# Loads, VectorE's and ScalarE's order and one TensorE step, rearranged inside the turns of a windowed attention

## The chip, the cores and the metric

The kernel runs on one core of a Trainium2 chip, in float32. The metric is device time in microseconds (us), the median of several runs. A core has TensorE (PE: matmuls, and PEld: its weight loads), VectorE (DVE), ScalarE (ACT), GpSimd (POOL) and SyncE (SP), which here only issues DMA transfers. Each engine works through its own list of instructions in order and waits on semaphores; an instruction that waits holds everything behind it on that engine.

## The reference, cut to what matters

```python
# attention: B=2, H=8, S=768, D=64, n_global=8, n_local=96
scores = scale * q @ k.T                        # per batch and head
keep   = (key < n_global) | (0 <= row - key < n_local)
scores = where(keep, scores - slope[h] * dist, -1e9)
a      = exp(scores - max); a = a / (sum(a) + 1e-9)
x      = (a @ v)                                # -> 1536 tokens x 512
# mixture of 4 experts, gates p = domain_probs / (sum + 1e-9)
out    = sum_e p[:, e] * (relu(x @ w1[e]) @ w2[e])
# a gated block
y      = ((out @ W1) * (out @ W2) @ W3) @ W_OUT
```

## The kernel before, in words

The program has three parts on TensorE. First the product of W3 and W_OUT is made ("fold", steps of three matmuls of 128x512). Then comes the attention. Then the dense part (experts and gated block), which takes most of the time. Every float32 product of fold and dense part is three matmuls of a high and a low part.

**Attention in turns.** A pair of heads of one batch is a segment; there are 8 segments of 6 units, 48 units in all. A unit is 128 query rows of two heads against a window of 256 keys (the first unit of a segment: 128 keys). Two units are a couple. The work is pipelined in turns g = -2 to 11, with four units to a group. In turn g each engine does this, in this order:

- PE (`block.tensor`): the scores of the units 4g+8 to 4g+11 (line 640), the products with v of the units 4g to 4g+3 (`attend`, line 669), the transposes of the units 4g+4 and 4g+5 (`turn_two`, line 652), some steps of the fold as the table `FOLD_STEPS` on line 298 says (in turn -1 two of them stand ahead of the transposes), and the transposes of the units 4g+6 and 4g+7. The transposes of the second two units want the copies out of PSUM of the first two, because they write the same two banks; from unit 28 on there are three banks (`THREE_BANKS`). In turns 10 and 11 the first three products of the dense part stand between.
- DVE (`vector`, line 612): for each of the four new units, bias table added and row minimum taken (`bias_and_max`, line 592), the reciprocals of the first couple (lines 602, 605), the last unit's `bias_and_max`, two of the bias tables of the eight heads in turns -2, -1 and 0 (`bias_of`, lines 421 and 423), the outputs of the units just attended (`outputs`, lines 569 and 575), the copy of the transposed unit 4g+5 (`copy_odd`, line 556), the reciprocals of the second couple, the copy of unit 4g+7.
- ACT (`scalar`, line 529): the exponentials of three new units (line 525), the copy of the transposed unit 4g+4 (`copy_even`, line 549), the exponentials of the fourth, the copy of unit 4g+6. In some turns work for fold and dense part stands before or after: copies of finished fold tiles (line 172), high parts of weights and tokens.
- POOL: the normalisation of the first couple (line 518), other work, the normalisation of the second couple, other work. The other work is low parts of fold tiles (`low_tile`, line 225), weight sums and low parts, and from turn 6 on sums and low parts of the tokens for the dense part (`sum_t1`, `sum_t2`, `b_split_low`: lines 1444, 1453, 1474). ACT's high part of such a sum waits for POOL's sum.
- SP (`block.sync`): the loads of q, k and v of segment s. There are two buffers of each. `load_qk(s)` waits until the scores of segment s-2 are done, `load_v(s)` until segment s-2 is attended. The list is qk, v, qk, v, ..., with the store of the gates behind v of segment 2, and in the last segment two stores of outputs between qk and v.

The gates of the experts (`gates`, lines 390 to 394: a reduction, an addition, a reciprocal, four multiplications on 12 columns) are made before the turns, behind the tables of heads 0 and 1.

```python
for seg in range(2, SEGS):          # SP, before
    windows.load_qk(sp, seg)        # waits: scores of seg - 2
    ...
    windows.load_v(sp, seg)         # waits: seg - 2 attended
```

Of the kernel before, what the change touches and what calls it, by code (L numbers as in the profile page):

```python
# [25 lines left out]
B, H, S, D = 2, 8, 768, 64  # L26
# [55 lines left out]
class Fold:  # L82
# [96 lines left out]
    def scalar(self, act):  # L179
        for s in range(2):  # L180
            c = self.half(s)
            act.dma_start(self.wo_raw[:, c], self.m_out[:, c]).then_inc(self.wo_loaded[s], 16)
        for g in range(4):
            j, c = g // 2, self.half(g % 2)
            act.wait_ge((self.mt_loaded if j else self.first_loaded)[g % 2], 16)
            self.nc.scalar.activation(self.mt_h[j][:, c], self.mt_raw[j][:, c], ACT.Copy).then_inc(self.first_hi, 1)
            if g:
                self.high_wo(act, g)
        self.high_tile(act, 2)
        for g in range(4, 6):  # L190
            self.high_wo(act, g)
        for g in range(6, KF):
            self.high_wo(act, g)
        for j in range(3, self.WIDE + 1):
            self.high_tile(act, j)
        for f in range(self.WIDE):
            self.copy_out(act, f)
        for f in range(self.WIDE):
            self.store(act, f)
        self.high_tile(act, self.WIDE + 1)  # L200
# [88 lines left out]
SEGS = 2 * PAIRS // 2  # L289
UNITS = SEGS * UPP  # L290
# [3 lines left out]
OUTS0 = OUTS // B  # L294
NS = 8
GROUP = PER_OUT
GROUPS = UNITS // GROUP
FOLD_STEPS = {-2: 3, -1: 3, 0: 4, 1: 4, 2: 4, 3: 4, 4: 4, 5: 4}
THREE_BANKS = (max(FOLD_STEPS) + 2) * GROUP
MAX_LOCAL = WIN - GK - P + 1  # L300
CELLS = WIN + P
# [146 lines left out]
class WindowAttention:  # L448
# [80 lines left out]
    def scalar(self, act, g):  # L529
        u, turned = GROUP * (g + 2), GROUP * (g + 1)  # L530
        if u < UNITS:
            for i in range(3):
                self.exponentials(act, u + i)
        if 0 <= turned < UNITS:
            self.copy_even(act, turned)
        if u < UNITS:
            self.exponentials(act, u + 3)
        if 0 <= turned < UNITS:
            self.copy_even(act, turned + 2)
# [69 lines left out]
            self.nc.vector.memset(self.den[s][:, :], 1e-9).then_inc(self.summed, 1)  # L609
        dve.wait_ge(self.summed, NS // 2)  # L610

    def vector(self, dve, g, bias):
        c, u, turned = 2 * (g + 2), GROUP * (g + 2), GROUP * (g + 1)
        if u < UNITS:
            for i in range(3):
                self.bias_and_max(dve, u + i)
            self.reciprocals(dve, c)
            self.bias_and_max(dve, u + 3)
        bias()
        if g >= 0:  # L620
            self.outputs(dve, g)
        if 0 <= turned < UNITS:
            self.copy_odd(dve, turned + 1)
        if u < UNITS:
            self.reciprocals(dve, c + 1)
        if 0 <= turned < UNITS:
            self.copy_odd(dve, turned + 3)
# [2140 lines left out]
def build(nc, q2, k2, v2, n_both, gate_in, weights, m3t, m_out, out):  # L2768
# [23 lines left out]
    with ExitStack() as ctx:  # L2792
        def sem(name):
# [8 lines left out]
        setup = Setup(nc, sem, low, high, n_both, gate_in, gates)  # L2802
# [3 lines left out]
                   for s in range(2)]  # L2806
        windows = WindowAttention(nc, sem, low, cells, high, bank, setup, q2, k2, v2, dense.x, x_stage, x_dram, x_stored,
                                  fold.staged)
# [3 lines left out]
        turns = range(-2, GROUPS)  # L2812
        FIRST_STEPS = fold.STEPS - sum(FOLD_STEPS.values())
        SPLITS = (B11, T1, B21, T2, B22, T3, T4)

        @block.sync
        def _(sp):
            fold.first_loads(sp)
            for j in range(2):
                fold.load_tile(sp, fold.WIDE + j)  # L2820
            with sp.If(setup.windows_fit(sp) == 1):
                windows.load_qk(sp, 0)
                windows.load_v(sp, 0)
                windows.load_qk(sp, 1)
                windows.load_v(sp, 1)
                fold.load_tile(sp, fold.WIDE + 2)
                fold.load_tile(sp, fold.WIDE + 3)
                dense.first_loads(sp)
                for seg in range(2, SEGS):
                    windows.load_qk(sp, seg)  # L2830
                    if seg == SEGS - 1:
                        windows.store(sp, OUTS0)
                        windows.store(sp, OUTS0 + 1)
                    windows.load_v(sp, seg)
                    if seg == 2:
                        setup.store_gates(sp)
                dense.gate_load(sp, 0)
                dense.load_piece(sp, 3)
                for g in range(OUTS0 + 2, OUTS):
                    windows.store(sp, g)  # L2840
            with sp.Else():
                for j in range(fold.WIDE + 2, KF):
                    fold.load_tile(sp, j)
                setup.store_gates(sp)
                dense.first_loads(sp)
                full.loads(sp)
                full.stores(sp)
                dense.gate_load(sp, 0)
                dense.load_piece(sp, 3)
            fold.all_stored(sp)  # L2850
            dense.sync(sp)
# [96 lines left out]
        @block.vector  # L2948
        def _(dve):
            nc.vector.memset(setup.blank[:, :], 0.0).then_inc(setup.blank_ready, 1)  # L2950
            fold.first_wo(dve)
            fold.low_wo(dve, 0)
            fold.first_low(dve, 0)
            for g in range(1, 4):
                fold.first_low(dve, g)
                fold.low_wo(dve, g)
            setup.decide(dve)
            for g in range(4, 6):
                fold.low_wo(dve, g)
            setup.bias_cells(dve)  # L2960
            for g in range(6, KF):
                fold.low_wo(dve, g)
            setup.bias_local(dve)
            setup.bias_kept(dve)
            for h in range(2):
                setup.bias_of(dve, h)
            setup.gates(dve)
            with dve.If(setup.windows_fit(dve) == 1):
                windows.small_terms(dve)
                for g in turns:  # L2970
                    def bias():
                        if g <= 0:
                            setup.bias_of(dve, 2 * g + 6)
                            setup.bias_of(dve, 2 * g + 7)
                    windows.vector(dve, g, bias)
                    if g == 10:
                        dense.b_split_low(dve, nc.vector, B21, 0)
                dense.add_u2(dve, 0)
                dve.wait_ge(dense.b_summed, 3)
                dense.sum_t4(dve, nc.vector, 0)  # L2980
                dense.b_split_low(dve, nc.vector, T4, 0)
                dense.vector(dve)
            with dve.Else():
                for h in range(2, H):
                    setup.bias_of(dve, h)
                dve.wait_ge(fold.staged, KF)
                full.vector(dve)
                dense.sum_t1(dve, nc.vector)
                dense.sum_t2(dve, nc.vector, 0)
                dense.sum_t3(dve, nc.vector, 0)  # L2990
                dense.sum_t4(dve, nc.vector, 0)
                nc.vector.memset(setup.scratch[:, 7:8], 0.0).then_inc(attn_done, 1)
                dense.b_split_low(dve, nc.vector, T4, 0)
                dense.b_split_low(dve, nc.vector, B22, 0)
                dense.add_u2(dve, 0)
                dense.vector(dve)

        @block.tensor
        def _(pe):
# [3 lines left out]
            with pe.If(setup.windows_fit(pe) == 1):  # L3003
# [3 lines left out]
                for g in turns:  # L3007
# [11 lines left out]
                    windows.turn_two(pe, GROUP * (g + 1))  # L3019
                    for _ in range(FOLD_STEPS.get(g, 0) - (2 if g == -1 else 0)):  # L3020
                        fold.later_step(pe, m)
# [84 lines left out]
```

## Time and profile before

| what | value |
|---|---|
| three runs, us | median 808.69, lowest 807.35, highest 812.75 |
| profiled execution, us | 806.98, span 805.1, mean granted clock 0.989 |
| PE busy in the span | 781.8 us (97%) |
| POOL / DVE / ACT busy | 550.5 (68%) / 492.4 (61%) / 341.6 us (42%) |
| attention, from its first scores to the last product with v | 28.94 to 145.78 us |

The span is the time from the first to the last instruction of the profiled execution; the run's own time is 1.9 us more. Busy time is the time in which an engine executes, and a granted clock of 1.0 is TensorE at 2.4 GHz, 0.5 at 1.2 GHz.

### The profile page before, as it was taken

The page shows a single profiled execution, that of the slowest core. Times are in us where ns is not written, and L with a number is a line of the kernel's source. Part 1 is how long each engine was busy: PE and PEld are TensorE (multiplying, and loading weights), DVE is VectorE, ACT ScalarE, POOL GpSimd, SP SyncE. Part 2 cuts the span into 40 slices and gives each one's busy share as a digit, 9 for nine tenths or more (in the row PEclk, how much of TensorE's full clock was granted, in tenths as well). Part 3 has the DMA queues.
Part 4 walks back from the last instruction along what each step waited for, and adds up shares of the span by engine and source line. Part 5 has one row for each costly group of instructions (what it writes and reads, how often), then busy time and mean ns, then how long its engine had stood idle before and what let it go on. Part 6 is the DMA issues. An engine that isn't in the chain of part 4 may idle for free.

```text
span 805.1 us, 14361 instructions
## 1 busy us (share of the span) xinstructions
PE 781.8 (97%) x4738; PEld 757.7 (94%) x4738; DVE 492.4 (61%) x1064; ACT 341.6 (42%) x733; POOL 550.5 (68%) x515
## 2 busy tenths in 40 slices
PE   9878987999999999999999999999999999999998
PEld 8657766999999999999999999999999999999998
DVE  7875665741453452462688867738748658777752
ACT  4545775442551342253255325516416417423320
POOL 3456876869888489389679674965956947963330
PEclk9989999999999999999999999999999999999999
DMA  9905345786777368468356997274373373358873
GB/s 319 364 14 198 109 158 171 267 309 266 276 263 302 125 241 311 157 208 330 129 213 256 389 360 280 82 256 153 112 262 119 118 255 119 118 184 275 262 248 121
DMA packets 70764, 175.12 MB, mean 218 GB/s; under 512 B 8080, under 2 KB 23584, under 8 KB 70688
## 3 DMA queue, kind: packets, MB, share of 16 engines
q1 hardware_dynamic: 68176, 168.74, 59.2%
q10 hardware_dynamic: 2448, 5.38, 1.9%
q8 instruction: 43, 0.70, 0.4%
q0 software_dynamic: 64, 0.03, 0.1%
q14 instruction: 33, 0.27, 0.1%
HBM read 115.89 MB, written 58.22 MB: 216 GB/s over the span
## 4 chain that ended last, share of the span: by engine, by line
PE 91%; DMA 3%; DVE 2%; ACT 2%; POOL 1%; issue 1%; SPq 0%; ACTq 0%; DVEq 0%
PE bank L50 29%; PE bank L51 28%; PE bank L52 28%; DMA k<-k 3%; PE bank L640 2%; PE bank L669 2%; ACT pr L525 1%; PE bank L652 1%; POOL pr L518 1%; DVE bias_w L421 1%; PE bank L243 1%; DVE pr L592 0%; DVE bias L423 0%; PE bank L257 0%; POOL bl L1474 0%
## 5 line engine op out<-in xcount | busy, mean ns | idle before, releaser
L50 PE MATMUL bank<-bh,ah 128*128 128x384 f32 x672 | 225.2, 335 | 0.3 <-POOL bl L1474 0.3
L52 PE MATMUL bank<-bh,al 128*128 128x384 f32 x672 | 224.5, 334 | 0.0
L51 PE MATMUL bank<-bl,ah 128*128 128x384 f32 x672 | 224.5, 334 | 0.0
L50 PEld LDWEIGHTS bank<-bh,ah 128*128 128x128 f32 x672 | 126.1, 188 | 1.5 <-issue 1.1
L51 PEld LDWEIGHTS bank<-bl,ah 128*128 128x128 f32 x672 | 126.1, 188 | 0.0
L52 PEld LDWEIGHTS bank<-bh,al 128*128 128x128 f32 x672 | 126.1, 188 | 0.0
L50 PE MATMUL bank<-sh,ah 128*128 128x384 f32 (+1 forms) x340 | 113.3, 333 | 0.0
L52 PE MATMUL bank<-sh,al 128*128 128x384 f32 (+1 forms) x340 | 113.1, 333 | 0.0
L51 PE MATMUL bank<-sl,ah 128*128 128x384 f32 (+1 forms) x340 | 113.1, 333 | 0.0
L50 PE MATMUL bank<-hh,w2h 128*128 128x384 f32 x256 | 85.5, 334 | 0.0
L51 PE MATMUL bank<-hl,w2h 128*128 128x384 f32 x256 | 85.5, 334 | 0.0
L52 PE MATMUL bank<-hh,w2l 128*128 128x384 f32 x256 | 85.5, 334 | 0.0
L1339 POOL TENSOR_TENSOR al<-raw,ah 128x512 fp32r<-128x512 f32 x56 | 72.0, 1308 | 11.1 <-ACT ah L1319 10.8
L1415 POOL TENSOR_TENSOR al<-raw,ah 128x512 fp32r<-128x512 f32 (+1 forms) x48 | 57.6, 1219 | 17.5 <-ACT ah L1409 17.5
L1944 ACT ACTIVATE parts<-bank 128x384 f32<-128x384 f32 x48 | 23.5, 489 | 108.6 <-PE bank L52 103.1
L518 POOL TENSOR_TENSOR pr<-pr,rden 128x512 f32<-128x512 f32 (+1 forms) x48 | 46.0, 984 | 29.6 <-DVE rden L605 29.6
L50 PEld LDWEIGHTS bank<-sh,ah 128*128 128x128 f32 x340 | 63.8, 188 | 0.5 <-DVE parts L2450 0.4
L52 PEld LDWEIGHTS bank<-sh,al 128*128 128x128 f32 x340 | 63.8, 188 | 0.0
L51 PEld LDWEIGHTS bank<-sl,ah 128*128 128x128 f32 x340 | 63.8, 188 | 0.0
L1426 POOL TENSOR_TENSOR w2l<-raw,w2h 128x1024 fp32r<-128x1024 f32 x16 | 38.4, 2402 | 31.6 <-ACT w2h L1421 31.3
L2245 POOL TENSOR_TENSOR sl<-b_sum,sh 128x384 fp32r<-128x384 f32 x32 | 31.9, 1021 | 40.0 <-ACT sh L1987 39.9
L525 ACT ACTIVATE pr<-pr,nmax 128x256 f32<-128x256 f32 (+1 forms) x96 | 45.8, 480 | 21.3 <-DVE nmax L592 20.7
(195 smaller groups left out, 1559.5 us busy)
## 6 DMA issues: line engine op xcount, KB each, us to landing
raw<-weights SPq DMA_DIRECT2D x56, 512.0 KB, 3.8
splits<-ah SPq DMA_DIRECT2D x28, 896.0 KB, 4.2
splits<-al SPq DMA_DIRECT2D x28, 896.0 KB, 6.4
ah<-splits SPq DMA_DIRECT2D x96, 256.0 KB, 4.0
al<-splits SPq DMA_DIRECT2D x96, 256.0 KB, 4.9
k<-k SPq DMA_DIRECT2D x8, 704.0 KB, 6.5
v<-v SPq DMA_DIRECT2D x8, 704.0 KB, 4.3
ah<-splits SPq DMA_DIRECT2D x32, 128.0 KB, 4.3
```

The lines of the kernel that those rows point to most:

```text
L50: nc.tensor.matmul(out, wh, xh, start=start, stop=False, skip_group_check=adds_on)
L51: nc.tensor.matmul(out, wh, xl, start=False, stop=False, skip_group_check=adds_on)
L52: return nc.tensor.matmul(out, wl, xh, start=False, stop=stop, skip_group_check=adds_on)
L518: self.nc.gpsimd.tensor_tensor(probs, probs, scale, ALU.mult).then_inc(self.normed, 1)
L525: last = self.nc.scalar.activation(cols, cols, ACT.Exp, bias=self.nmax[u // 2 % (NS // 2)][:, r + h:r + h + 1], scale=-1.0, accum_out=self ...
L640: last = self.nc.tensor.matmul(self.scores_of(u, h), self.q[s][head, i * P:(i + 1) * P], self.k[s][head, key0:key0 + self.width(u)], start ...
L669: last = self.nc.tensor.matmul(out, self.v[s][:, t * P + D * h:t * P + D * (h + 1)], self.pt[u % GROUP][:, col:col + P], start=m == 0, sto ...
L1339: last = nc.gpsimd.tensor_tensor(self.al[s][:, c], self.raw_of(*self.user(r))[:, c], self.ah[s][:, c].bitcast(F32), ALU.subtract)
L1415: self.nc.gpsimd.tensor_tensor(self.al[s][:, to], src, self.ah[s][:, to].bitcast(F32), ALU.subtract).then_inc(self.dn_low, 1)
L1426: self.nc.gpsimd.tensor_tensor(self.w2l[:, c], self.raw_of(kind, n)[:, :], self.w2h[:, c].bitcast(F32), ALU.subtract).then_inc(self.w2_low, 1)
L1944: self.nc.scalar.activation(self.s1[i % 2][:, :], self.bank[self.banks(i)[0]][:, 0:TT], ACT.Copy).then_inc(self.snapped, 1)
L2245: self.nc.gpsimd.tensor_tensor(self.sl[b][k][:, :], self.t_raw(i, b), self.sh[b][k][:, :].bitcast(F32), ALU.subtract).then_inc(self.t_low, 1)
```

## The change

It touches five places, and no arithmetic is added or removed.

1. SP's list: q and k of segment 3 come ahead of v of segment 2, and so on, so that each load stands where its buffer comes free; the store of the gates and the two stores of outputs move with it.
2. The bias tables: four instead of two before the turns, and one at the end of each of the turns -2 to 1 instead of two in the middle of each of the turns -2 to 0.
3. The gates: from before the turns to the end of turn 2.
4. DVE and ACT inside a turn: all four `bias_and_max` ahead of the reciprocals; ACT's first copy behind two units of exponentials instead of three. In turn -2 and from turn 6 on (`inverts_late`) the second couple's reciprocals move into the next turn, behind its first `bias_and_max`.
5. One fold step moves from turn -2 to turn -1, where it stands between the two pairs of transposes.

```diff
-FOLD_STEPS = {-2: 3, -1: 3, 0: 4, 1: 4, 2: 4, 3: 4, 4: 4, 5: 4}
+FOLD_STEPS = {-2: 2, -1: 4, 0: 4, 1: 4, 2: 4, 3: 4, 4: 4, 5: 4}
     def scalar(self, act, g):
         if u < UNITS:
-            for i in range(3):
-                self.exponentials(act, u + i)
+            self.exponentials(act, u)
+            self.exponentials(act, u + 1)
         if 0 <= turned < UNITS:
             self.copy_even(act, turned)
         if u < UNITS:
+            self.exponentials(act, u + 2)
             self.exponentials(act, u + 3)
...
+    def inverts_late(g):
+        return g < -1 or GROUP * (g + 1) >= THREE_BANKS
+
+    def vector(self, dve, g):
         if u < UNITS:
-            for i in range(3):
+            self.bias_and_max(dve, u)
+        if u and self.inverts_late(g - 1) and u - GROUP < UNITS:
+            self.reciprocals(dve, c - 1)
+        if u < UNITS:
+            for i in range(1, 4):
                 self.bias_and_max(dve, u + i)
             self.reciprocals(dve, c)
-            self.bias_and_max(dve, u + 3)
-        bias()
         if g >= 0:
             self.outputs(dve, g)
         if 0 <= turned < UNITS:
             self.copy_odd(dve, turned + 1)
-        if u < UNITS:
+        if u < UNITS and not self.inverts_late(g):
             self.reciprocals(dve, c + 1)
         if 0 <= turned < UNITS:
             self.copy_odd(dve, turned + 3)
...
-                for seg in range(2, SEGS):
-                    windows.load_qk(sp, seg)
-                    if seg == SEGS - 1:
-                        windows.store(sp, OUTS0)
-                        windows.store(sp, OUTS0 + 1)
+                windows.load_qk(sp, 2)
+                windows.load_qk(sp, 3)
+                for seg in range(2, 5):
                     windows.load_v(sp, seg)
-                    if seg == 2:
-                        setup.store_gates(sp)
+                    windows.load_qk(sp, seg + 2)
+                setup.store_gates(sp)
+                windows.load_v(sp, 5)
+                windows.load_qk(sp, 7)
+                for n in range(2):
+                    windows.store(sp, OUTS0 + n)
+                    windows.load_v(sp, 6 + n)
...
-            for h in range(2):
+            for h in range(4):
                 setup.bias_of(dve, h)
-            setup.gates(dve)
...
                 for g in turns:
-                    def bias():
-                        if g <= 0:
-                            setup.bias_of(dve, 2 * g + 6)
-                            setup.bias_of(dve, 2 * g + 7)
-                    windows.vector(dve, g, bias)
+                    windows.vector(dve, g)
+                    if g < 2:
+                        setup.bias_of(dve, g + 6)
+                    if g == 2:
+                        setup.gates(dve)
```

## Rows read from the trace of the kernel before

**Rows 1.** Busy time by stage: length, each engine's busy us (instructions), clock, DMA
```profile
core 0: us, PE busy (x) PEld busy (x) DVE busy (x) ACT busy (x) POOL busy (x), PEclk, DMA share, GB/s
28.94:145.78 116.84, 97.79 (x829) 79.35 (x828) 74.25 (x298) 73.48 (x236) 82.92 (x77) 0.93 0.43 146
145.78:800.00 654.22, 654.19 (x3773) 652.97 (x3771) 394.85 (x720) 254.66 (x478) 457.26 (x422) 1.00 0.64 226
```

**Rows 2.** PE's timeline: start, duration, instruction, the idle time before it and its releaser
```profile
39.90 0.63 PE L652 MATMUL bank<-ident,pr 128*128 128x128 f32 x4 [2.24 <-ACT pt L549]
42.85 1.08 PE L652 MATMUL bank<-ident,pr 128*128 128x128 f32 x4 [2.33 <-DVE pt L556]
...
55.85 0.63 PE L652 MATMUL bank<-ident,pr 128*128 128x128 f32 x4 [3.17 <-DVE pt L556]
...
69.62 1.19 PE L640 MATMUL bank<-k,q 64*128 64x128 f32 x8 [2.38 <-DMA k<-k]
...
96.76 0.93 PE L640 MATMUL bank<-k,q 64*128 64x128 f32 x8 [1.09 <-DMA k<-k]
...
111.27 1.09 PE L652 MATMUL bank<-ident,pr 128*128 128x128 f32 x4 [2.40 <-POOL pr L518]
...
124.29 1.24 PE L640 MATMUL bank<-k,q 64*128 64x128 f32 x8 [4.34 <-DMA k<-k]
```

**Rows 3.** Busy time by stretch, columns as in Rows 1: slow clock, and turn 3
```profile
124.77:128.18 3.41, 3.41 (x31) 2.76 (x30) 1.48 (x10) 0.88 (x4) 1.73 (x2) 0.50 0.02 8
78.43:86.47 8.04, 8.04 (x72) 6.69 (x71) 5.51 (x24) 5.14 (x19) 7.88 (x10) 1.00 0.23 93
```

**Rows 4.** SP's timeline: issues of v and k behind turn 1, and of the last k
```profile
60.90 0.33 SPq L508 DMA_DIRECT2D v<-v  x1
...
62.30 0.43 SPq L502 DMA_DIRECT2D k<-k  x1
...
117.07 0.43 SPq L502 DMA_DIRECT2D k<-k  x1
```

**Rows 5.** The page's DMA issues: instruction, KB each, median us from issue to landing
```profile
k<-k SPq DMA_DIRECT2D x8, 704.0 KB, 6.5
```

**Rows 6.** PE's timeline: scores of turn 0; first fold step and second transposes of turn 3
```profile
43.87 3.16 PE L640 MATMUL bank<-k,q 64*128 64x256 f32 x16
...
82.89 0.47 PE L50 MATMUL bank<-fold_wo_h,fold_mt_h 128*128 128x512 f32 x1
...
85.72 0.82 PE L652 MATMUL bank<-ident,pr 128*128 128x128 f32 x6
```

**Rows 7.** Timelines of DVE and POOL: table and gate instructions, a copy, POOL beside
```profile
26.70 0.43 DVE L421 SCALAR_TENSOR_TENSOR bias_w<-bias_dist,bias_keep 128x256 f32<-128x256 f32 x1
...
28.49 0.42 DVE L394 TENSOR_TENSOR g_out<-g_raw,g_sum 128x12 f32<-128x12 f32 x4
...
50.62 1.13 DVE L423 SCALAR_TENSOR_TENSOR bias<-bias_dist,bias_keep 128x128 f32<-128x128 f32 x1
...
51.56 2.41 POOL L225 TENSOR_TENSOR fold_mt_l<-fold_mt_raw,fold_mt_h 128x1024 fp32r<-128x1024 f32 x1
...
51.67 2.58 DVE L421 SCALAR_TENSOR_TENSOR bias_w<-bias_dist,bias_keep 128x256 f32<-128x256 f32 x1
...
84.22 0.68 DVE L556 COPY pt<-bank 128x512 f32<-128x512 f32 x1
```

**Rows 8.** ACT's timeline into turn 6: last copy of turn 5, first exponential, first copy
```profile
103.68 0.60 ACT L549 ACTIVATE pt<-bank 128x512 f32<-128x512 f32 x1 [2.27 <-PE bank L652]
...
107.60 0.49 ACT L525 ACTIVATE pr<-pr,nmax 128x256 f32<-128x256 f32 x1
...
110.55 0.58 ACT L549 ACTIVATE pt<-bank 128x512 f32<-128x512 f32 x1
```

**Rows 9.** POOL's timeline in turn 6: two normalisations, the first token sum
```profile
110.14 2.04 POOL L518 TENSOR_TENSOR pr<-pr,rden 128x512 f32<-128x512 f32 x2 [3.23 <-DVE rden L605]
112.14 1.81 POOL L1444 TENSOR_TENSOR x<-x 128x768 f32<-128x768 f32 x1
```

More of the change, by code:

```diff
@@ L610, in small_terms @@
         dve.wait_ge(self.summed, NS // 2)
-    def vector(self, dve, g, bias):
+    @staticmethod
+    def inverts_late(g):
+        return g < -1 or GROUP * (g + 1) >= THREE_BANKS
+    def vector(self, dve, g):
         c, u, turned = 2 * (g + 2), GROUP * (g + 2), GROUP * (g + 1)
         if u < UNITS:
-            for i in range(3):
+            self.bias_and_max(dve, u)
[3 more added lines that the diff above has]
+            for i in range(1, 4):
                 self.bias_and_max(dve, u + i)
             self.reciprocals(dve, c)
-            self.bias_and_max(dve, u + 3)
-        bias()
         if g >= 0:
@@ L2983, in _ @@
             with dve.Else():
-                for h in range(2, H):
+                for h in range(4, H):
                     setup.bias_of(dve, h)
+                setup.gates(dve)
                 dve.wait_ge(fold.staged, KF)
```

## The prediction

> **What bounds the kernel now.** I read the busy times by stage first. Behind the attention PE is busy for 654.19 of 654.22 us at full clock, so nothing there can be gained by order, and nothing is waited for. In the attention PE is busy for 97.79 of 116.84 us at a mean granted clock of 0.93 [rows 1]. So 19.05 us are idle, and the rest of what this stage can give is clock. PE's timeline then shows seven idle stretches, 2.24 + 2.33 + 3.17 + 2.38 + 1.09 + 2.40 + 4.34 = 17.95 us [rows 2]; the other 1.1 us are shorter ones near the end. The clock falls to 0.50, the 1.2 GHz level, in five stretches like the one shown, 3.41 us each and full of PE work, so each costs 1.7 us: some 8.5 us [rows 3]. There is one behind the pair of idles in turn -1 and one behind each of those of 3.17, 2.38, 2.40 and 4.34 us; behind the 1.09 there is none. In all 27.5 us could be won. Turn 3, which has no idle stretch, takes 8.04 us, all of it PE [rows 3].
>
> A gain at the end of the attention moves the dense part as a whole: its PE waits for nothing, its first weight pieces and token parts hang on the same turns, and POOL, the busiest feeder, is busy for 457 of 654 us there [rows 1].
>
> **The loads.** Three idles are for k (2.38, 1.09, 4.34: 7.81 us) [rows 2]. Take the first: k of segment 3 is issued at 62.30, right behind v of segment 2 at 60.90 [rows 4], which waits for attended units of turn 1, while its own buffer was free when the scores of turn 0 ended, at 47.0 (43.87 + 3.16) [rows 6]. A load lands 6.5 us after issue at the median [rows 5], so issued at 47 it is there by 55 and wanted at 67.2 (69.62 - 2.38). For segment 7, k is issued at 117.07 behind v [rows 4] and comes 4.34 late; its buffer is free after the scores of turn 6, one and a half turns sooner. A turn without fold steps is at least 5.2 us of PE (turn 3's 8.04 less 2.83 from 82.89 to 85.72, its four steps [rows 3, 6]), so k comes about 8 us sooner and lands some 3.5 us early. SP's stores of outputs now stand ahead of v of segments 6 and 7; the outputs come before or just after the attended units those wait for, and v has a turn of cover. The gates' store waits for turn 2, long past. Removed: 7.81 idle and two slow stretches, 3.4: **11.2 us**, with no new cost; without the cover a late load would cost its 6.5.
>
> **Tables, order and the fold step, turns -1 to 1.** The idles 2.24, 2.33 and 3.17 wait for copies of ACT and DVE [rows 2], behind two tables per turn. A table is two instructions; alone the first, wider one takes 0.43, beside POOL 2.58, ending 0.3 behind POOL's instruction of 2.41, and the narrower second took 1.13 beside another one [rows 7]. So one table instruction gets through at each end of a POOL instruction. Two tables before the turns take the place of the gates there, 0.55 us each against 1.1: nothing. In turn -1 the first maximum no longer waits for two tables, ACT copies unit 0 two units of exponentials after it, and the moved step fills 0.7 (2.83 / 4) [rows 6]; left is what the copy of unit 1, behind all four maxima and a reciprocal, ends later than that step: an estimated 0.3 of the 4.57 us. In turn 0 the copy comes ahead of the table: no idle is left. The table at the end of turn 0 meets the rest of POOL's 2.41 us instruction and a normalisation (1.0, half of 2.04 [rows 9]), so turn 1's maxima start an estimated 2.6 late. Cover: in turn 3 the odd copy ends at 84.90 and is wanted about 85.9, 0.2 into the transposes [rows 6, 7], and the fourth unit's maxima, now ahead of the wait for ACT, give an estimated 0.7 more (two instructions of the tables' 0.43, a little overlapped): 1.7, and 0.4 from turn 1's narrow first unit. Left: 0.5. Removed: 7.74 idle and two slow stretches, 3.4, less 0.8: **10.3 us**.
>
> **Turn 2** has ACT late: after the last copy of a turn come weight and fold parts. In turn 6 that puts the first exponential 3.9 us behind that copy [rows 8], in turn 2 about as much. With the load's idle gone this leaves 0.4.
>
> **The gates at the end of turn 2.** The before trace has their four multiplications at 0.42 us together, with no POOL work beside [rows 7]. Lower bound: hidden, 0; no gain, since the tables take their old place. Upper: each of the five instructions that read two operands or run fast waits for an end of POOL's list, as the tables did: what is left of a 2.4 us instruction, then normalisations (2.04 a pair [rows 9]) and weight sums. At about 1 us each that makes turn 3's maxima an estimated 4.8 us late, less the cover of 1.7: 3.1 idle, and a slow stretch behind it, 1.7. I take 2.5 + 1.7 = 4.2, near the upper end, because the tables' rows are the nearest: same engine, two SBUF operands, same neighbour.
>
> The Trainium skill (GPSIMD Engine Reference, section Specifications) says that GpSimd's SBUF interfaces are shared with VectorE, with contention for instructions with two SBUF inputs. The tables' rows agree [rows 7]; by that rule the tiny multiplications are held like wide ones, and the gates cost the upper end, 4.8: a sum of 15.4 instead of 16.0. If the rule were no concern of such short ones, the sum would be 20.2.
>
> **Turn 6.** The 2.40 idle is put down to POOL, but the transpose of unit 31 also waits for ACT's copy of unit 28, which ends at 111.13, just before PE starts at 111.27 [rows 2, 8]. That copy now stands behind two units of exponentials: two of 0.49 sooner, 1.0. ACT's late start stays. So 1.4 is left; no slow stretch (none behind 1.09): 2.6 us won. If the clock falls, 1.6 of it goes.
>
> **Turns 7 to 11.** Here no fold step fills PE, and the long wait for k is gone that gave POOL time. POOL has from turn 6 to the second token sum five pairs of normalisations at 2.04 or a little less and three instructions of 1.81 [rows 9], up to 15.6 us back to back, as much as PE's own three turns of 5.2, and the start waits for ACT. ACT's high part of that sum waits for it, and behind it stand turn 9's exponentials and the copy of unit 40. Bounds: nothing, or every POOL instruction on the path, 5.4 (three times 1.81). I take 1.0 in turns 7 and 8 and 2.0 in turn 9, between the ends; then 1.6 in turns 10 and 11 where 1.1 was. Late reciprocals cost nothing as long as POOL is behind anyway; they free the odd copy. New cost: 3.5 us.
>
> **Sum.** 11.2 + 10.3 + 2.6 = 24.1 won; less 0.4 (turn 2), 4.2 (gates) and 3.5 (turns 7 to 11): **16.0 us**. The profiled execution took 806.98 (span 805.1): 791.0. The median of the runs lies 1.7 above that execution and the lowest 0.4; I forecast **791**, since the profile is nearer to the lower runs.
>
> **Rivals.**
> - *Clean*: gates and POOL hide too. 24.1 - 0.4 - 0.5 = 23.2, so 784; with every idle and slow stretch gone 779.5. For it: turn 3 hid everything. Chance 0.22.
> - *Loads alone pay*: the waits of turns -1 to 1 return at other copies. 11.2 - 3.5 = 7.7: 799. Against it: the tables are plainly ahead of the copies now. Chance 0.12.
> - *Given back in the dense part*: PE starts sooner than its first weight low parts are ready, and idles until the old schedule: all 16.0 come back, 807. Against it: those parts hang on turns that shorten too. Chance 0.06.
> - *Late reciprocals, slower*: from turn 6 on, the second couple's normalisation waits for the next scores (half of 3.16 at full clock [rows 6], 1.6) and one unit's maxima (two of at most the tables' 0.43 [rows 7], 0.9). If the second transposes of turns 7 to 11 wait for that in full, and the clock falls each time, it is 5 x (2.5 + 1.7) = 21.0 on top of 791: 812. It decides from 3.2 us a turn (16.0 / 5). For it: POOL is short there. Against it: these transposes come half a turn later. Chance 0.05.
>
> **Numbers.** The forecast has 0.55. About 1%, 8 us, can be told from no change, so faster is below 800.6. Forecast and clean lie below it, and nearly all of loads alone: 0.55 + 0.22 + 0.11 = 0.88. Slower needs 816.9, beyond the last rival's price: 0.03. Same 0.09. The range: the gates and POOL at no cost and part of the clean case, 782, up to loads alone, 799.
>
> **What would show it.** Right: no PE idle for k; no idle above 0.5 in turns -1 to 1; gate multiplications of 0.6 to 2.4 us in turn 3's start; PE idle in turn 6 for ACT's copy; about two slow stretches at most instead of five; the dense part still 654 us. Wrong: k landing late, tables' 2.6 us instructions ahead of a copy that PE wants, or PE idle behind the last product with v.

## The result, and the profile after

The changed kernel takes 786.26 us (median of 4 runs, 785.91 to 787.16) against 808.02 (median of 4, 804.41 to 812.75): a ratio of 0.973, 95% interval 0.968 to 0.978. The profiled execution took 786.44 us, 20.5 less than the one of before. Forecast were 791 and a range of 782 to 799: the sign and the mechanism hold, and the gain came out 4.5 us larger than the sum.

Line numbers have moved by up to 7: scores L647, transposes L659, ACT's and DVE's copies L550 and L557, maxima L593.

**By stage**, the answer to [rows 1] (length, each engine's busy us, clock):

```profile
28.90:124.91 96.01, 89.40 (x830) 73.45 (x829) 73.75 (x304) 72.27 (x236) 83.06 (x76) 1.00 0.52 181
124.91:779.50 654.59, 654.56 (x3774) 652.97 (x3772) 395.54 (x720) 254.69 (x479) 457.30 (x422) 1.00 0.64 225
```

The whole gain is in the attention: 116.84 became 96.01 us, at full clock throughout. The dense part kept its 654 us (0.37 more).

**What PE still waits for**, the answer to [rows 2]: every idle of 0.1 us or more in the attention, from PE's timeline (start, duration, instruction, idle before it and its releaser).

```profile
54.36 0.63 PE L659 MATMUL bank<-ident,pr 128*128 128x128 f32 x4 [0.16 <-DVE pt L557]
...
62.90 0.63 PE L659 MATMUL bank<-ident,pr 128*128 128x128 f32 x4 [0.30 <-DVE pt L557]
...
71.74 0.41 PE L659 MATMUL bank<-ident,pr 128*128 128x128 f32 x2 [0.84 <-ACT pt L550]
...
72.91 0.63 PE L659 MATMUL bank<-ident,pr 128*128 128x128 f32 x4 [0.76 <-DVE pt L557]
...
95.91 0.63 PE L659 MATMUL bank<-ident,pr 128*128 128x128 f32 x4 [1.42 <-ACT pt L550]
...
101.65 0.66 PE L659 MATMUL bank<-ident,pr 128*128 128x128 f32 x4 [0.25 <-POOL pr L518]
...
114.19 0.63 PE L659 MATMUL bank<-ident,pr 128*128 128x128 f32 x4 [1.68 <-ACT pt L550]
...
121.78 0.41 PE L50 MATMUL bank<-bh,ah 128*128 128x384 f32 x1 [1.21 <-POOL bl L1481]
```

No row is for k any more, none stands in turns -1 and 0 (the first is turn 1's), and the largest is 1.68 us. Together they are 6.6 us where 19.05 were idle. So 12.4 of the 20.8 us came from waits. The other 8.4 fit the five slow stretches (the 3.4 us at clock 0.50, 1.7 us lost in each), which are all gone.

**The loads**, the answer to [rows 4, 5]: SP's issues of k of segment 3 and of segment 7 with the v behind it, and the page's row for k.

```profile
40.88 0.45 SPq L502 DMA_DIRECT2D k<-k  x1
...
91.98 0.43 SPq L502 DMA_DIRECT2D k<-k  x1
...
99.32 0.33 SPq L508 DMA_DIRECT2D v<-v  x1
```

```profile
k<-k SPq DMA_DIRECT2D x8, 704.0 KB, 5.6
```

K of segment 3 goes out at 40.88 (before: 62.30), k of segment 7 at 91.98 (before: 117.07), each ahead of the v that had held it back.

**A table behind turn 0**, the answer to [rows 7] (DVE's and POOL's timelines):

```profile
45.00 0.68 DVE L557 COPY pt<-bank 128x512 f32<-128x512 f32 x1
...
47.40 1.75 DVE L421 SCALAR_TENSOR_TENSOR bias_w<-bias_dist,bias_keep 128x256 f32<-128x256 f32 x1
49.08 1.12 DVE L423 SCALAR_TENSOR_TENSOR bias<-bias_dist,bias_keep 128x128 f32<-128x128 f32 x1
...
46.52 2.35 POOL L225 TENSOR_TENSOR fold_mt_l<-fold_mt_raw,fold_mt_h 128x1024 fp32r<-128x1024 f32 x1
```

The table is still held by POOL, 2.8 us for its two instructions, but the copy that PE wants was made at 45.00, ahead of it.

**The gates at the end of turn 2** (DVE's and POOL's timelines):

```profile
64.24 0.19 DVE L390 TENSOR_REDUCE g_sum<-g_raw 128x12 f32<-128x48 f32 x1
64.47 1.51 DVE L391 TENSOR_SCALAR g_sum<-g_sum 128x12 f32<-128x12 f32 x1
66.01 0.23 DVE L392 RECIPROCAL g_sum<-g_sum 128x12 f32<-128x12 f32 x1
66.27 2.04 DVE L394 TENSOR_TENSOR g_out<-g_raw,g_sum 128x12 f32<-128x12 f32 x4
68.24 0.41 DVE L593 CUSTOM_DVE_ANT_0 pr<-bank,bias_w 128x256 f32<-128x256 f32 x1
...
63.59 2.35 POOL L225 TENSOR_TENSOR fold_mt_l<-fold_mt_raw,fold_mt_h 128x1024 fp32r<-128x1024 f32 x1
65.91 1.61 POOL L518 TENSOR_TENSOR pr<-pr,rden 128x256 f32<-128x256 f32 x2
67.47 0.73 POOL L1299 TENSOR_TENSOR a_sum<-raw 128x256 f32<-128x256 f32 x1
```

The gates take 4.0 us (64.24 to 68.24). The addition on 12 columns ends with POOL's instruction (65.98 and 65.94), and the four multiplications take 2.04 together. Reduction and reciprocal (0.19 and 0.23) are not held, though POOL works beside them too. Turn 3's maxima start behind that, and two of its transposes wait, 0.84 and 0.76.

**ACT in turns 6 and 9**, the answer to [rows 8] (ACT's timeline):

```profile
89.30 0.60 ACT L550 ACTIVATE pt<-bank 128x512 f32<-128x512 f32 x1 [1.50 <-PE bank L659]
...
93.22 0.49 ACT L525 ACTIVATE pr<-pr,nmax 128x256 f32<-128x256 f32 x1
...
95.19 0.58 ACT L550 ACTIVATE pt<-bank 128x512 f32<-128x512 f32 x1
...
110.75 0.85 ACT L1477 ACTIVATE bh<-b_sum 128x768 fp32r<-128x768 f32 x1 [1.75 <-POOL b_sum L1460]
...
113.47 0.57 ACT L550 ACTIVATE pt<-bank 128x512 f32<-128x512 f32 x1
```

Turn 6 starts 3.9 us behind the last copy as before, and its copy at 95.19 now follows two units of exponentials. In turn 9 ACT stands for 1.75 us for POOL's token sum ahead of the exponentials, and the copy at 113.47 releases the 1.68 us idle.

### The profile page after: what moved, and what is told of

It reads as the page before. It is cut to its first block, busy times and chain, and to the rows that moved or that the text cites. A ratio compares the mean times of both kernels' runs of the same rounds, so it can differ in the third digit from the quotient of the medians.

```text
span 784.5 us, 14361 instructions
## 1 busy us (share of the span) xinstructions
PE 773.3 (99%) x4738; PEld 751.0 (96%) x4738; DVE 492.3 (63%) x1064; ACT 340.4 (43%) x733; POOL 551.0 (70%) x515
## 4 chain that ended last, share of the span: by engine, by line
PE 89%; ACT 4%; POOL 3%; DVE 2%; issue 1%; DMA 1%; ACTq 0%; DVEq 0%
PE bank L50 29%; PE bank L52 29%; PE bank L51 29%; ACT pr L525 2%; POOL pr L518 2%; PE bank L676 1%; PE bank L659 1%; PE bank L647 1%; DVE pr L593 1%; POOL bl L1481 1%; DMA fold_mt_raw<-m3t 1%; DVE pt L557 0%; PE bank L257 0%; DVE bias L423 0%; ACT ah L1326 0%
## 5 line engine op out<-in xcount | busy, mean ns | idle before, releaser
L1326 ACT ACTIVATE ah<-raw 128x1024 fp32r<-128x1024 f32 x28 | 29.6, 1058 | 58.5 <-POOL raw L1302 58.5
L2428 DVE TENSOR_TENSOR bank<-bank,gate 128x384 f32<-128x384 f32 x24 | 13.4, 559 | 66.0 <-PE bank L52 66.0
```

The source lines that it names most:

```text
L1326: nc.scalar.activation(self.ah[s][:, 0:4 * QUART], self.raw_of(*self.user(r))[:, :], ACT.Copy).then_inc(self.a_raw_high, 1)
L2428: nc.vector.tensor_tensor(bank, bank, gate, ALU.mult).then_inc(self.dn_scaled, 1)
```

## The experiments

Twelve more runs follow: eleven new kernels, and the kernel after once more. Each stands beside runs of the kernel before on the same chip, to which its ratio is taken. The chips differ, so the ratios compare better across the table than the medians do. The table has the median with that ratio, and from the profiled execution the length of the attention (first scores to the end of the last product with v, a little more than the stretches above), PE's idle time in it, the slow stretches in it, and the rest of PE's time behind it.

| kernel | median us | ratio (95%) | attention | idle | slow | rest |
|---|---|---|---|---|---|---|
| before | 808.02 | | 116.91 | 19.05 | 5 | 656.07 |
| after | 786.26 | 0.973 (0.968-0.978) | 96.08 | 6.61 | 0 | 656.34 |
| loads_only | 798.10 | 0.989 (0.984-0.993) | 109.05 | 13.47 | 4 | 656.36 |
| order_only | 792.78 | 0.983 (0.978-0.987) | 102.49 | 10.93 | 1 | 656.32 |
| no_late | 791.75 | 0.981 (0.977-0.986) | 99.49 | 9.43 | 0 | 656.35 |
| three_exps | 790.63 | 0.980 (0.975-0.984) | 100.49 | 7.95 | 2 | 656.35 |
| after_again | 788.14 | 0.976 (0.973-0.979) | 96.15 | 6.59 | 0 | 656.09 |
| gates_turn10 | 786.36 | 0.974 (0.970-0.977) | 94.14 | 5.00 | 0 | 657.74 |
| act_later | 785.34 | 0.972 (0.969-0.975) | 94.66 | 3.56 | 1 | 657.15 |
| both | 783.86 | 0.971 (0.968-0.974) | 91.81 | 2.42 | 0 | 657.65 |
| best | 782.31 | 0.971 (0.968-0.973) | 91.79 | 2.46 | 0 | 656.23 |
| tables_mid | 787.54 | 0.978 (0.975-0.980) | 96.91 | 7.45 | 0 | 656.11 |
| fold_old | 786.93 | 0.976 (0.973-0.978) | 96.25 | 6.61 | 0 | 656.72 |
| gates_first | 786.23 | 0.975 (0.973-0.978) | 95.04 | 5.42 | 0 | 656.33 |

### The two halves: loads_only and order_only

loads_only is the kernel before with the new list of SP (part 1 of the change). order_only is the kernel after with the old order of q, k and v, the store of the gates moved behind v of segment 5 (they are ready only after turn 2).

```diff
 # order_only, against after
-                windows.load_qk(sp, 2)
-                windows.load_qk(sp, 3)
-                for seg in range(2, 5):
+                for seg in range(2, SEGS):
+                    windows.load_qk(sp, seg)
...
                     windows.load_v(sp, seg)
-                    windows.load_qk(sp, seg + 2)
+                    if seg == 5:
+                        setup.store_gates(sp)
```

> The kernel before with SP's new list of loads alone. Theory (each wait is its own): the three idles for k, 7.81 us, go with the two slow-clock stretches behind two of them, 3.4, so 808.0 - 11.2 = 797; the idles of 2.2 to 3.2 us in turns -1 to 1 and the 2.4 of turn 6 stay, with three slow stretches. With up to 3.5 us given back in turns 7 to 11, 800. Rival (the loads were hidden by the late copies anyway, another wait takes their place): 805 to 808.

> The changed kernel with the old order of q, k and v in SP's list; only the gates' store stands later than before, behind v of segment 5, since the gates are now made in turn 2. Theory: k of segments 3, 5 and 7 is late again by about 1.4, 1.4 and 4.3 us, with one slow stretch of 1.7, and some 2 us of that takes the place of the idles in turns 9 and 11: 786.3 + 6 to 9 = 792 to 795. If parts add without meeting, 797.5. Rival (the shorter turns of the new order do not need the loads sooner): 786 to 788.

PE's timeline in loads_only, the wait of turn 0 and the new one of turn 9; then in order_only the wait for the last k:

```profile
55.94 0.73 PE L652 MATMUL bank<-ident,pr 128*128 128x128 f32 x4 [3.28 <-DVE pt L556]
...
127.28 0.63 PE L652 MATMUL bank<-ident,pr 128*128 128x128 f32 x4 [2.08 <-POOL pr L518]
```

```profile
109.63 0.98 PE L647 MATMUL bank<-k,q 64*128 64x128 f32 x8 [4.01 <-DMA k<-k]
```

With the loads alone no wait for k is left, and the attention is 7.9 us shorter. That is less than the 11.2 us of waits and slow stretches that hung on k, because other waits come in their place: turn 2, where the first wait for k was, now waits 0.85 us, turn 8 waits 0.33, and turn 9 waits 2.08 with a slow stretch behind it. That the waits for k had given POOL and ACT this time is the likely reason; it was not tried apart. With the order alone the waits for k stay (1.11, 2.04, 4.01) and those of turns -1 to 1 are gone; the attention is 14.4 us shorter. The two sum to 22.3, and both together gave 20.8. So the loads bring 7.9 us to the kernel before and 6.4 (102.49 less 96.08) to one that has the new order: neither is 11.2. Both times lie in their expected ranges.

### Parts of the order: no_late, three_exps, tables_mid, fold_old

Each undoes one part of the change in the kernel after.

```diff
 # no_late: no reciprocals in the next turn
-        return g < -1 or GROUP * (g + 1) >= THREE_BANKS
+        return False
 # three_exps: ACT's old order
-            self.exponentials(act, u)
-            self.exponentials(act, u + 1)
+            for i in range(3):
+                self.exponentials(act, u + i)
...
-            self.exponentials(act, u + 2)
 # tables_mid: the turn's table behind the first reciprocals
             self.reciprocals(dve, c)
+        bias()
         if g >= 0:
             self.outputs(dve, g)
 # fold_old
-FOLD_STEPS = {-2: 2, -1: 4, ...
+FOLD_STEPS = {-2: 3, -1: 3, ...
```

> The changed kernel with the second couple's reciprocals always in their own turn. Theory (late reciprocals cost nothing from turn 6 on; in turn -2 they keep VectorE from waiting for ScalarE ahead of the table and the next maximum): about 1.5 us of idle come back in turn -1, nothing from turn 6 on: 787 to 789. Rival (late reciprocals hold POOL up from turn 6 on): 1 to 3 us faster, 783 to 785.

> The changed kernel with ScalarE's first copy behind three units of exponentials, as before. Theory (in turns with a late ScalarE, PE waits for this copy, and each unit is 0.98 us): turn 6's idle goes from 1.42 to 2.4, turn 9's from 1.68 to 2.7, turns 2 and 3 get up to 1 us each, and a slow stretch of 1.7 may come with the longer ones: 789 to 793. Rival (POOL's normalisation ended the idle of turn 6, as the profile puts it): no change there, 786 to 787.

> After the change, but the one head table of each of turns -2 to 1 stands behind the reciprocals of the turn's first couple, ahead of VectorE's outputs and its odd copy, where the kernel before has its tables. Theory: a table of 1.75 us or more ahead of the odd copy is what made TensorE wait in turns -1 to 1: 0.7 to 3 us of idle time return there, with a slow stretch or without, time 787.5 to 791. Rival: the order of maxima and copies alone cured those turns, the table's place is indifferent: attention within 0.5 us of after, time 786 to 788.

> After the change, with the old number of TensorE's fold steps in turns -2 and -1 (three each). Theory: the moved step is a small matter, since the tables' and copies' new order is what cures turn -1: 0 to 0.7 us more idle time in turn -1, time 786 to 787.5. Rival: the step is the cover of turn -1, without it 1.5 us of idle time and a slow stretch return: 788 to 790.

no_late, timelines of DVE, ACT and PE at the start of turn -1:

```profile
34.56 0.16 DVE L603 TENSOR_REDUCE sums<-den 128x4 f32<-128x8 f32 x1 [1.55 <-ACT pr L525]
...
37.01 0.51 ACT L525 ACTIVATE pr<-pr,nmax 128x256 f32<-128x256 f32 x1 [2.49 <-DVE nmax L593]
...
39.50 1.35 PE L659 MATMUL bank<-ident,pr 128*128 128x128 f32 x8 [1.76 <-ACT pt L550]
```

The late reciprocals are a gain, 3.4 us of attention, and the time of 791.75 is above both expected ranges. At the end of turn -2 DVE would stand 1.55 us for ACT's last exponentials; the next turn's first maximum stands behind that, ACT then waits 2.49 us for it, and PE 1.76 us for ACT's copy. From turn 7 to turn 9 there are waits of 0.64, 0.54 and 1.89 where after has 0.25 and 1.68: 1.1 us more, where nothing was expected.

three_exps, timelines of ACT and PE in turn 6:

```profile
99.56 0.57 ACT L549 ACTIVATE pt<-bank 128x512 f32<-128x512 f32 x1
...
100.28 0.63 PE L658 MATMUL bank<-ident,pr 128*128 128x128 f32 x4 [2.40 <-POOL pr L518]
```

The wait of 2.40 us comes back to the digit, put down to POOL again, though only ACT's order was touched. It ends 0.15 us behind ACT's copy (99.56 + 0.57). So the copy was the releaser in the kernel before too. The third unit of exponentials ahead of the first copy also costs 1.01 in turn -1 and, with slow stretches behind the waits of turns 3 and 9 (1.81 and 2.08), 4.4 us of attention in all. Behind the 2.40 of turn 6 there is no slow stretch here, as there was in before and in loads_only. The time is in the expected range; turn 9's wait was expected at 2.7.

tables_mid, timelines of DVE and PE in turn -1:

```profile
37.18 0.39 DVE L421 SCALAR_TENSOR_TENSOR bias_w<-bias_dist,bias_keep 128x256 f32<-128x256 f32 x1
37.49 1.13 DVE L423 SCALAR_TENSOR_TENSOR bias<-bias_dist,bias_keep 128x128 f32<-128x128 f32 x1
38.54 0.68 DVE L557 COPY pt<-bank 128x512 f32<-128x512 f32 x1
...
39.37 0.63 PE L660 MATMUL bank<-ident,pr 128*128 128x128 f32 x4 [1.21 <-DVE pt L557]
```

One table in the old place makes one wait, 1.21 us in turn -1, and none in turns 0 and 1; after's small waits of turns 1 and 2 (0.16 and 0.30) are gone. In all it is 0.8 us of attention, the lower end of what was expected. Its time lies in both expected ranges; the new wait, right behind the table and the copy that it delays, decides for the table's place. But most of the 7.74 us of turns -1 to 1 did not hang on that place alone. In turn -1 the late reciprocals and ACT's order each keep a wait away (1.76 in no_late, 1.01 in three_exps). What one table a turn instead of two, and all maxima ahead of the reciprocals, bring was not tried apart.

fold_old shows no wait in turn -1 at all, and the same idle time. The moved fold step is worth nothing here, the lower end of what its theory allowed.

### What is left: gates_turn10, act_later, both, gates_first, best

after_again is the kernel after once more, on the chip of the next three. gates_turn10 makes the gates at the end of turn 10, their store and the first load of the dense part's gate weights behind the last stores of outputs. act_later moves three of ACT's pieces behind its exponentials and copies. both does both. gates_first makes the gates ahead of the turns, behind the four tables. best has act_later's order and the gates in three pieces, their store where after has it.

```diff
 # act_later
-                    if g == 6:
-                        act.wait_ge(windows.x_out, OUTS0)
-                        dense.b_split_high(act, B11, 0)
                     windows.scalar(act, g)
+                    if g == 6:
+                        act.wait_ge(windows.x_out, OUTS0)
+                        dense.b_split_high(act, B11, 0)
                     if g in (1, 3, 5):
                         dense.up_sums_high(act, g // 2)
+                    if g in (1, 3):
                         dense.up_raw_high(act, g // 2)
...
-                    if g == 8:
-                        dense.b_split_high(act, T2, 0)
                     if g == 9:
+                        dense.b_split_high(act, T2, 0)
                         dense.b_split_high(act, B21, 0)
                     if g == 10:
                         dense.b_split_high(act, B22, 0)
+                        dense.up_raw_high(act, 2)
 # best, beside these: DVE behind the turn's own steps
                     if g == 2:
-                        setup.gates(dve)
+                        setup.gates(dve)              # sum, addition, reciprocal
+                    if g == 3:
+                        setup.gates_out(dve, (0, 1))  # two multiplications
+                    if g == 4:
+                        setup.gates_out(dve, (2, 3))
```

> The changed kernel once more, to compare with the three others on the same chip: 786.

> The changed kernel with the gates made in turn 10, behind VectorE's last token part, and their store and the first gate load behind the output stores in SP's list. Theory (the five held gate instructions, 4.0 us beside POOL, make turn 3's maxima late): the two idles of turn 3, 0.84 and 0.76, go: 784.5 to 785. Rival (turn 3 is late for another reason, as ScalarE is in turn 2): both stay, 786.3; or the gates hold up the dense part's first token parts: 787 or more.

> The changed kernel with three pieces of ScalarE's work for the dense part later: the high part of B11 from ahead of turn 6's exponentials to behind them, that of the third weight tile from the end of turn 5 to the end of turn 10, that of T2 from turn 8, where it waits 1.75 us for POOL, to the end of turn 9. Theory (ScalarE's late exponentials are the wait in turns 6 and 9): idles 1.42 and 1.68 go, 783 to 784. Rival (POOL's list is the bound of turns 6 to 11): the gain comes back as a longer wait for POOL's low part of T2, 1.2 now, or for its normalisations: 785.5 to 786.5.

> Both edits together. Theory (two separate waits): 781.5 to 783. Rival (POOL is the bound from turn 6 on, so what turn 3 wins is lost there): 784 to 786.

> After the change, with the gates computed ahead of the turns, behind the four early head tables, so that turn 2 has none. Theory: turn 3's two waits (1.6 us) go, and the turns start up to 1.1 us (the gates' time when alone) later: time 785 to 787. Rival: the gates are held there too and the late start costs as much as the waits or more: 787 to 789.

> ScalarE's later order as in act_later, and the gates cut in three: reduction, addition and reciprocal at the end of turn 2, two of the four multiplications at the end of turn 3, two at the end of turn 4; their store stays where it is after the change. Theory: spread, the gates' instructions fit under TensorE's cover of each turn, so turn 3's two waits (0.84 and 0.76 us) go as they did with the gates in turn 10, and nothing is given back in the dense part: attention 91.5 to 92.5 us, time 781.5 to 783.5. Rival: each instruction held beside GpSimd still makes a wait of its own, or the dense part's first 0.8 us wait comes back: attention 93.5 or more, time 784 to 786.

**gates_turn10.** Both waits of turn 3 are gone and the attention is 2.0 us shorter (94.14 against 96.15): the gates made them. But the dense part gives 1.65 back (657.74 against 656.09), so the time misses the expected 784.5 to 785. Its PE timeline has a new wait, and ACT's timeline shows a weight's high part that comes late:

```profile
139.86 0.45 PE L50 MATMUL bank<-bh,ah 128*128 128x384 f32 x1 [0.85 <-DVE parts L2352]
...
135.15 1.06 ACT L1326 ACTIVATE ah<-raw 128x1024 fp32r<-128x1024 f32 x1 [1.90 <-issue]
```

In both the same happens (657.65), and in best, whose gates' store stands where after has it, not (656.23). The place of the store and of the load behind it in SP's list fits that; it was not tried apart from the gates' time. The time of both, 783.86, is above its expected 781.5 to 783 by what the dense part gives back.

**act_later.** The waits of turns 6 and 9 shrink to 0.18 each. Turn 3's two waits are those of after, yet here a slow stretch follows them (PE's timeline, then the stretch by its busy times):

```profile
72.38 0.41 PE L659 MATMUL bank<-ident,pr 128*128 128x128 f32 x2 [0.83 <-ACT pt L550]
...
73.55 0.63 PE L659 MATMUL bank<-ident,pr 128*128 128x128 f32 x4 [0.76 <-DVE pt L557]
```

```profile
74.81:78.21 3.40, 3.40 (x25) 2.52 (x24) 2.89 (x16) 3.00 (x8) 3.40 (x4) 0.50 0.20 77
```

That stretch takes back 1.7 of the 3.0 us of idle time won; the attention is 1.5 shorter than after_again's, and the median of 785.34 misses the expected 783 to 784. The rest of PE's time holds 0.7 us of waits in the dense part, most of them one for a load at 433 us.

**gates_first.** Ahead of the turns the gates are alone (DVE's timeline):

```profile
29.81 0.17 DVE L391 TENSOR_SCALAR g_sum<-g_sum 128x12 f32<-128x12 f32 x1
...
30.28 0.42 DVE L394 TENSOR_TENSOR g_out<-g_raw,g_sum 128x12 f32<-128x12 f32 x4
```

The addition takes 0.17 instead of 1.51, the four multiplications 0.42 instead of 2.04. Turn 3's waits go, PE waits 0.24 us for the first maximum instead, and the attention is 1.0 shorter than after's. The time is that of after, within the expected range: this execution's first scores stand 0.76 later than after's (29.66 and 28.90), behind a fold in which PE waits 0.43 us for ACT at 6 us, long before the gates. In three_exps, where the gates are not in front, they stand at 29.79. So the time says little, the two waits that are gone say what the gates did.

**best.** Its DVE timeline shows the multiplications at the end of turns 3 and 4, still held, and its row by stage the attention at full clock:

```profile
72.69 0.60 DVE L397 TENSOR_TENSOR g_out<-g_raw,g_sum 128x12 f32<-128x12 f32 x2
...
80.53 2.06 DVE L397 TENSOR_TENSOR g_out<-g_raw,g_sum 128x12 f32<-128x12 f32 x2
```

```profile
29.03:120.82 91.79, 89.33 (x830) 73.59 (x829) 74.19 (x304) 72.32 (x236) 83.00 (x76) 1.00 0.54 187
```

The second two take 2.06 us, as long as four did at once, and PE does not wait in turns 3 to 5: the hold stays, and each piece fits under its turn's cover. The time is in the expected range. Of 91.79 us 2.5 are idle. The median is 782.31 us (781.89 to 783.68), and all five runs lie below every run of the kernel after. In the profiled executions it is 4.2 us shorter than after.

## Why the prediction was right

By its own terms, between the two profiled executions:

| term | predicted | measured |
|---|---|---|
| loads | 11.2 | 7.81 idle, two slow stretches: 11.2 |
| turns -1 to 1 | 10.3 | 7.74 less 0.16, two slow stretches: 11.0 |
| turn 6 | 2.6 | 2.40 less 1.42, one slow stretch: 2.7 |
| turn 2 | -0.4 | -0.30 |
| gates | -4.2 | 0.84 + 0.76, no slow stretch: -1.6 |
| turns 7 to 11 | -3.5 | 0.25 + 1.68 + 1.21, less 1.1: -2.0 |
| dense part | 0 | -0.4 |
| sum | 16.0 | 20.6 (806.98 less 786.44 is 20.5) |

- **Loads.** The reading that k stood behind a v that waits was right, and no wait for k is left. The term is not a price by itself: alone (loads_only) it brings 7.9 us, close to the 7.7 of the rival "loads alone pay", which takes 3.5 for new waits in the late turns. Taken out of the changed kernel (order_only) the loads are worth 6.4. So the 11.2 in the table is what hung on k in the profile before, and only the sum of all terms is a price.
- **Turns -1 to 1.** Right in kind. The residuals of 0.3 and 0.5 were too careful (0.16 in all). Giving the moved fold step a share was wrong: fold_old has no wait without it.
- **Turn 6.** The step that rested on a doubt of the releaser (ACT's copy, not POOL's normalisation) was right to 0.02 us: 1.4 was forecast, 1.42 measured, and three_exps brings the 2.40 back.
- **Gates.** This is the term that was mis-sized: 4.2 us were charged, 2.5 of idle time and 1.7 for a slow stretch, and 1.6 were paid. The hold was right in kind. The addition and the four multiplications took 3.55 us together, where about 1 us was put for each of the five. How late this makes turn 3 shows beside gates_turn10, which has no gates there (DVE's timeline, turn 3's first maximum):

```profile
64.70 0.42 DVE L593 CUSTOM_DVE_ANT_0 pr<-bank,bias_w 128x256 f32<-128x256 f32 x1 [0.31 <-PE bank L647]
```

  In after it starts at 68.24, 3.5 us later, not 4.8. As PE waits 1.6 us, the cover was 1.9, close to the 1.7 reckoned. So the delay was put too long, 0.9 us in the idle time charged. The other 1.7 us, the slow stretch, did not come in after's profiled execution, but it came behind the same two waits in act_later. No row of before says which of the two it would be. That the gates make the 1.6 us is shown by gates_turn10, gates_first and best, which have neither wait.
- **The rule weighed.** The addition has one tensor input and was held until POOL's instruction ended, 1.51 us against 0.17 alone; the multiplications took 2.04 beside POOL and 0.42 alone [rows 7]. The Trainium skill (GPSIMD Engine Reference, section Specifications) names two kinds that contend, instructions in a 2-port mode and instructions with two SBUF inputs. For the multiplications the trace agrees, short as they are; whether the addition ran in such a mode no run here shows. The sum of 20.2, reckoned for the case that short instructions are not held, lies near the measured 20.5 by chance: they were held, and cost PE 1.6 us; other terms came out better. Spread as in best the hold cost nothing.
- **Turns 7 to 11.** The mechanism was right, ACT waiting for POOL's sum with exponentials and a copy behind it; turns 7 and 8 cost 0.25 where 1.0 was put. act_later, which moves that piece of ACT, takes turn 9's wait from 1.68 to 0.18.
- **Rivals.** "Late reciprocals" had the sign of that edit wrong: from turn 7 to turn 9 they save 1.1 us of waits, and in turn -1 they keep away another 1.76, which the working of that turn does not name (no_late). "Given back in the dense part" did not happen in after; gates_turn10, where the gates come late, gives 1.65 us back there. The measured time lies nearer to "clean" (784) than to the 791 forecast.
- **Luck.** The terms that came out better than forecast are the gates (2.6 us), turns 7 to 11 (1.5) and turns -1 to 1 (0.7). Of the gates' share the 1.7 us of a slow stretch are luck: act_later pays them behind the same waits.

What stays open: after_again's six runs fall in two groups, 786.2 to 786.8 (three) and 789.5 to 789.8 (three). Its profiled execution, 786.50, is of the first. The granted clock is 0.998 in each run of the second group, as in act_later's profiled execution with its one slow stretch, and 0.999 or 1.0 in the first. A slow stretch behind turn 3's waits would explain 1.7 of the 3.0 us between the groups; no execution of the second group was profiled, so this is not shown.

## What to carry to other kernels

In a list that is worked in order, put each load where its buffer comes free: a load behind another one's wait shows as an idle time of the consumer "for the DMA", while the transfer itself is short. Put what an engine does for a later stage (tables, gates, token sums) behind the copy that TensorE wants next, and cut it so that each piece fits under one turn's cover; then the hold by a neighbour engine cost nothing here. Where a wait is put down to an engine, look which other release ended within a few tenths of it. And judge a part by adding it alone and by removing it from the whole: the loads, 11.2 us of waits and slow stretches in the profile, brought 7.9 alone and 6.4 beside the rest.

## What the runs showed of the hardware

- VectorE instructions on 12 columns were held beside GpSimd as wide ones were: the addition took 1.51 us beside a GpSimd instruction, ending 0.04 us behind it, and 0.17 alone; two multiplications took 2.06 in best, where four took 0.42 alone. Not every instruction was held: the reduction (0.19) and the reciprocal (0.23) took the same in both.
- The same waits of TensorE (0.84 and 0.76 us, 0.41 of work between them) were followed by a stretch at the 1.2 GHz level in one profiled execution (act_later) and by none in five (after, after_again, no_late, tables_mid, fold_old). The wait of 2.40 us in turn 6 was followed by one in before and loads_only and by none in three_exps. So these waits have no fixed price: 1.6 or 3.3 us, and 2.4 or 4.1.
